# The second softmax's turns: from TensorE transposes of 128 by 128 to VectorE transposes in blocks of 32 by 32

### Which function is being tuned?

```python
def sm_attn(qq, kk, vv):
    s = scale * np.matmul(qq, kk.transpose(0, 1, 3, 2))
    s = s - np.max(s, axis=-1, keepdims=True)
    a = np.exp(s)
    a = a / (np.sum(a, axis=-1, keepdims=True) + 1e-09)
    return np.matmul(a, vv)
p_packed = sm_attn(p, k, v)               # batch 8, heads 8, 32 x 64
out = sm_attn(q, p_packed, p_packed)      # 576 x 64 per head
...
g = x @ w_gate                            # x: 4608 x 512, d_ff 1536
x = (g * (1.0 / (1.0 + np.exp(-g))) * (x @ w_val)) @ w_out
h = x @ w_in                              # d_ff 2048
g = np.where(h >= 1, h, np.where(h <= -1, 0.0, (h + 1) ** 2 / 4.0))
return g @ w_out2
```

### Which lines change?

Four TensorE transposes to the token-major layout ("back") and four back again ("turn2") per 256 tokens, with ScalarE's copies to SBUF and out of PSUM, are replaced by VectorE's transpose, which turns each block of 32 by 32 in itself. 32 tokens by 32 packed rows of one head are such a block, so the softmax over the packed rows is along the free dimension after it. The softmax now works on halves of 288 tokens (2 x 9 blocks of 32 on 128 partitions: 128x576) in place of 256, 256 and 64 tokens. The multiply by the reciprocals is VectorE's in place of GpSimd's. Maximum, subtraction and exponential now run in place in SBUF. The turned weights are written to `a_raw`, from which ScalarE cuts the high part and GpSimd the low part (VectorE for the very first half).

```diff
-                elif name == "back":
-                    x, g = args
-                    ps = take(j)
-                    q.wait_ge("s2_kept", 4 * x + (2 if g == 0 else 4))
-                    for c, at in enumerate(tiles_of(g)):
-                        for par in range(2):
-                            to = (2 * c + par) * P
-                            done = e.transpose(ps[:, to:to + P], s2T[par][:, at:at + P], ident[:, :])
-                    done.then_inc(sems["back"], 1)
-                elif name == "turn2":
...
-                            done = e.transpose(ps[:, to:to + P], a[:, of:of + P], ident[:, :])
-                    done.then_inc(sems["turned2"], 1)
...
+                elif name == "tokens_up":
+                    x, h = args
+                    k = 2 * x + h
+                    q.wait_ge("at_kept", 2 * k - 2)
+                    q.wait_ge("s2", k + 1)
+                    for par in range(2):
+                        e.transpose(a2[h][:, par * NSQ:(par + 1) * NSQ, :].rearrange("p b m -> p (b m)"),
+                                    bank[(scored_in[k] + par) % NBANK][:, 0:HALF]).then_inc(sems["tokens_up"], 1)
+                elif name == "center2":
...
+                    e.tensor_reduce(stat[:, 0, 0:2 * NSQ], a2[h][:, :, :], AX.X, ALU.max).then_inc(sems["max2"], 1)
                     q.wait_ge("max2", k + 1)
...
+                    e.tensor_tensor(a2[h][:, :, :], a2[h][:, :, :],
+                                    stat[:, 0, 0:2 * NSQ, None].broadcast_to([P, 2 * NSQ, M]), ALU.subtract
                                     ).then_inc(sems["centered2"], 1)
                 elif name == "norm2":
...
+                    q.wait_ge("recip2", 3 * k + 3)
+                    e.tensor_tensor(a2[h][:, :, :], a2[h][:, :, :],
+                                    stat[:, 2, :, None].broadcast_to([P, 2 * NSQ, M]), ALU.mult
+                                    ).then_inc(sems["a_ready"], 1)
+                elif name == "tokens_down":
+                    x, h = args
+                    k = 2 * x + h
+                    q.wait_ge("gate_val", 2 * SLOTS * (x - 1))
+                    q.wait_ge("a_ready", k + 1)
+                    for par in range(2):
+                        e.transpose(a_raw[x % 2][:, par, h * HALF:(h + 1) * HALF],
+                                    a2[h][:, par * NSQ:(par + 1) * NSQ, :].rearrange("p b m -> p (b m)")
+                                    ).then_inc(sems["at_kept"], 1)
```

The places of the steps in a round of 24 slots, before and after (the VectorE steps are now put behind everything else in their slot):

```diff
-                                  (6, "pack_T", 0), (7, "scores2", 0), (8, "scores2", 1), (10, "back", 0),
-                                  (11, "exp2", 0), (12, "norm2", 0), (14, "back", 1), (14, "turn2", 0), (15, "exp2", 1),
-                                  (16, "norm2", 1), (16, "back", 2), (17, "exp2", 2), (18, "norm2", 2),
-                                  (18, "turn2", 1), (20, "turn2", 2)):
+                                  (6, "pack_T", 0), (8, "scores2", 0), (10, "scores2", 1), (13, "exp2", 0), (17, "exp2", 1)):
...
-            at[19].append(("cut_a", x, 0))
-            at[21].append(("cut_a", x, 1))
+            at[17].append(("cut_a", x, 0))
+            at[22].append(("cut_a", x, 1))
...
+        if r < B - 1:
+            for slot, name, h in ((8, "tokens_up", 0), (10, "tokens_up", 1), (12, "center2", 0), (14, "norm2", 0),
+                                  (15, "tokens_down", 0), (16, "center2", 1), (18, "norm2", 1), (20, "tokens_down", 1)):
+                at[slot].append((name, r + 1, h))
```

More of the change, by code:

```diff
@@ L33 @@
 NBANK = 4
-GROUPS = -(-KT // 2)
+SQ = 32
+NSQ = HALF // SQ
 OVER = S - P
@@ L92, in stage @@
     def stage(self, name, x, g=0):
-        k, k2 = 2 * x + g, GROUPS * x + g
+        k = 2 * x + g
         banks = {
@@ L98, in stage @@
             "pack_T": (("pp_ready", x + 1),),
-            "scores2": (("s2_kept", 2 * k + 1), ("s2_kept", 2 * k + 2)),
-            "back": (("centered2", k2 + 1),),
-            "turn2": (("a_lo", k2 + 1),) if x == 0 else (("at_kept", k2 + 1 - GROUPS),),
+            "scores2": (("tokens_up", 2 * k + 1), ("tokens_up", 2 * k + 2)),
         }
@@ L132, in head @@
         put("load_q", 1)
-        stage("back", 0, 0)
+        put("tokens_up", 0, 0), put("center2", 0, 0), put("exp2", 0, 0)
+        put("tokens_up", 0, 1), put("norm2", 0, 0)
         put("mix_wy", 0, 0), put("mix_wy", 0, 1)
-        stage("exp2", 0, 0), stage("back", 0, 1)
-        stage("exp2", 0, 1), stage("norm2", 0, 0), stage("norm2", 0, 1)
+        put("center2", 0, 1)
         self.build()
-        stage("back", 0, 2), stage("turn2", 0, 0), stage("exp2", 0, 2), put("cut_a", 0, 0)
-        stage("norm2", 0, 2), stage("turn2", 0, 1)
-        put("cut_a", 0, 1)
+        put("exp2", 0, 1), put("tokens_down", 0, 0), put("cut_a", 0, 0)
+        put("norm2", 0, 1), put("tokens_down", 0, 1), put("cut_a", 0, 1)
     def plan(self, r):
@@ L191, in plan @@
         if r == 0:
-            at[0][:0] = ("turn2", 0, 2), ("cut_a", 0, 2)
             at[0] += ("mix_wy", 0, 2), ("mix_wy", 0, 3)
@@ L246, in round @@
         at, behind = self.plan(r), self.behind(r)
-        banked = ("scores1", "soft1", "exp1", "turn1", "recip1", "pack", "pack_T", "scores2", "back", "exp2", "norm2", "turn2")
+        banked = ("scores1", "soft1", "exp1", "turn1", "recip1", "pack", "pack_T", "scores2")
         for slot in range(SLOTS):
@@ L362, in ramp @@
             self.unit(q, k)
-SEMS = ("s1 s1_kept max1 exp1 recip1 turned1 w_kept pack packed pack_T pp_ready s2 s2_kept back max2 centered2 exp2 "
-        "recip2 a_ready turned2 at_kept built g_hi g_lo a_hi a_lo gate_val tanh silu y_ready "
+SEMS = ("s1 s1_kept max1 exp1 recip1 turned1 w_kept pack packed pack_T pp_ready s2 tokens_up max2 centered2 exp2 "
+        "recip2 a_ready at_kept built g_hi g_lo a_hi a_lo gate_val tanh silu y_ready "
         "mixed_y yh yl product_y kept_y sum_y const k_in0 k_in1 q_in0 q_in1 p_in0 p_in1 v_in w_raw0 w_raw1 x3_0 x3_1 x3_2 "
@@ L410, in program @@
         wi_raw = right("wi_raw", [P, 2, KM, P], F32, two)
-        a2 = [right(f"a2{n}", [P, 2 * H, M], F32, two) for n in range(2)]
+        two.enter_context(nc.sbuf_tensor("upper_gap", [P, 4 * H * M], F32, side="right"))
         x3 = [right(f"x3_{n}", [P, KM, HALF], F32, two) for n in range(3)]
@@ L419, in program @@
         wT = [right(f"wT{n}", [P, KT, P], F32, two) for n in range(2)]
-        s2T = [right(f"s2T{n}", [P, S], F32, two) for n in range(2)]
-        a2.append(right("a22", [P, 2 * H, M], F32, two))
+        a2 = [right(f"a2{n}", [P, 2 * NSQ, M], F32, two) for n in range(2)]
         ident = sb("ident", [P, P], F32, one)
@@ L426, in program @@
         stat1 = ring("stat1", 2, [P, 8], F32, one)
-        stat2 = ring("stat2", 3, [P, 3, 2 * H], F32, one)
+        stat2 = ring("stat2", 2, [P, 3, 24], F32, one)
         w_raw = ring("w_raw", 2, [P, NP, 2, BC], F32, one)
@@ L465, in program @@
             tiles.append(x)
-        turned_in = [j for name, *_, j in order.steps if name == "turn2"]
+        scored_in = [j for name, *_, j in order.steps if name == "scores2"]
         last = order.last_banks % NBANK
@@ L555, in attention_done @@
             q.wait_ge("turned1", 4 * B)
[L556 to L561, removed]
+            q.wait_ge("at_kept", 4 * B)
         def tensor(e):
@@ L672, in tensor @@
                         ps = take(j + w)
-                        q.wait_ge("a_lo", GROUPS + HALVES * (r - 1) + n + 1 if r else 2 + n)
+                        q.wait_ge("a_lo", HALVES * r + n + 1)
                         q.wait_ge("g_lo", 2 * i + 2)
@@ L776, in scalar @@
                                      ).then_inc(sems["w_kept"], 1)
-                elif name == "scores2":
+                elif name == "exp2":
                     x, h = args
[L779 to L800, removed]
+                    q.wait_ge("centered2", 2 * x + h + 1)
+                    e.activation(a2[h][:, :, :], a2[h][:, :, :], ACT.Exp, scale=SCALE).then_inc(sems["exp2"], 1)
                 elif name == "cut_wy":
@@ L818, in scalar @@
                                      ).then_inc(sems["g_hi"], 1)
-                elif name == "cut_a" and args[0]:
+                elif name == "cut_a":
                     x, n = args
                     q.wait_ge("gate_val", 2 * SLOTS * (x - 1))
-                    q.wait_ge("at_kept", GROUPS * (x - 1) + 2 + n)
+                    q.wait_ge("at_kept", 4 * x + 2 * n + 2)
                     tokens = slice(n * HALF, (n + 1) * HALF)
@@ L947, in vector @@
                                   ).then_inc(sems["pp_ready"], 1)
[L948 to L956, removed]
+                elif name == "tokens_up":
[8 more added lines that the diff above has]
+                    x, h = args
+                    k, stat = 2 * x + h, stat2[h]
+                    q.wait_ge("tokens_up", 2 * k + 2)
+                    q.wait_ge("a_ready", k - 1)
+                    e.tensor_reduce(stat[:, 0, 0:2 * NSQ], a2[h][:, :, :], AX.X, ALU.max).then_inc(sems["max2"], 1)
```

(32 more changed lines are left out.)

### What does the profiler show before the change?

The page is one execution under the profiler, slowest core; times in us unless marked ns, Lnnn a source line. Parts: engine busy times, 40 slices in busy tenths (PEclk is TensorE's granted clock), DMA queues, the critical chain, the costliest instruction groups (busy, mean ns, idle before and its releaser), DMA issues.

```text
span 1488.5 us, 26411 instructions
## 1 busy us (share of the span) xinstructions
PE 1463.9 (98%) x10232; PEld 1310.3 (88%) x10232; DVE 850.7 (57%) x1593; ACT 783.4 (53%) x1608; POOL 782.1 (53%) x836
## 2 busy tenths in 40 slices
PE   5999999999999999999999999999999999999999
PEld 3888898989889898998988989898898889898887
DVE  3898777879878786988633433342352343334222
ACT  3655545454544545445455654565564565546554
POOL 2667776666666665777545434344343343343342
PEclk9999999999999999999999999999999999999999
DMA  8778999889888887796564354354345336334341
GB/s 307 263 274 300 330 314 294 273 252 327 258 285 282 284 292 245 248 315 218 166 222 135 128 184 136 113 184 147 101 136 197 100 108 225 100 127 164 99 142 50
DMA packets 162765, 309.75 MB, mean 208 GB/s; under 512 B 14161, under 2 KB 102225, under 8 KB 162641
## 3 DMA queue, kind: packets, MB, share of 16 engines
q0 software_dynamic: 48240, 163.34, 33.9%
q1 hardware_dynamic: 114400, 144.72, 29.0%
HBM read 263.45 MB, written 44.56 MB: 207 GB/s over the span
## 4 chain that ended last, share of the span: by engine, by line
PE 95%; DVE 3%; ACT 1%; DMA 1%; issue 0%; SPq 0%; DVEq 0%; ACTq 0%
PE bank L577 88%; PE bank L661 3%; DVE yl_raw L997 1%; PE bank L628 1%; PE bank L611 1%; PE bank L591 1%; PE bank L638 1%; PE bank L649 1%; PE bank L600 1%; DMA k_in<-kT 0%; DVE xl L1057 0%; DVE g_lo L977 0%; DVE yl_raw L983 0%; DVE x L1016 0%; DVE yl_raw L987 0%
## 5 line engine op out<-in xcount | busy, mean ns | idle before, releaser
L1193 POOL TENSOR_TENSOR g3l<-g3l_raw,g3h 128x384 fp32r<-128x384 f32 x192 | 198.9, 1036 | 430.0 <-ACT g3h L897 429.7
L1068 DVE TENSOR_TENSOR total<-bank,kept 128x384 f32<-128x384 f32 x192 | 107.0, 557 | 468.7 <-PE bank L577 242.7
L1148 POOL TENSOR_TENSOR yl<-yl_raw,yh 128x576 fp32r<-128x576 f32 x168 | 243.5, 1450 | 135.9 <-ACT yh L839 135.1
L577 PE MATMUL bank<-yh,wy 128*128 128x288 f32 x1344 | 304.5, 302 | 2.3 <-DVE x L1008 1.3
L577 PEld LDWEIGHTS bank<-yh,wy 128*128 128x128 f32 x1344 | 224.6, 188 | 29.5 <-issue 27.9
L577 PE MATMUL bank<-a_hi,g_hi 128*128 128x288 f32 x768 | 230.1, 300 | 3.7 <-DVE a_lo L1041 1.9
L577 PE MATMUL bank<-wo3h,g3l 128*128 128x512 f32 x576 | 227.8, 396 | 0.0
L577 PE MATMUL bank<-xh,wi_lo 128*128 128x384 f32 x672 | 227.4, 338 | 0.0
L577 PE MATMUL bank<-xh,wi_hi 128*128 128x384 f32 x672 | 227.3, 338 | 0.0
L577 PE MATMUL bank<-wo3h,g3h 128*128 128x512 f32 x576 | 226.9, 394 | 0.0
L577 PE MATMUL bank<-xl,wi_hi 128*128 128x384 f32 x672 | 226.9, 338 | 0.0
(11 more groups left out here) (98 smaller groups left out, 2617.5 us busy)
## 6 DMA issues: line engine op xcount, KB each, us to landing
wy<-wy_scratch POOLq DMA_DIRECT2D x147, 512.0 KB, 5.1
w_raw<-w_gate SPq DMA_DIRECT2D x48, 512.0 KB, 4.9
w_raw<-w_val SPq DMA_DIRECT2D x48, 512.0 KB, 6.4
wi_hi<-w_scratch POOLq DMA_DIRECT2D x47, 512.0 KB, 4.0
wi_lo<-w_scratch POOLq DMA_DIRECT2D x47, 512.0 KB, 4.7
wi_hi<-w_scratch POOLq DMA_DIRECT2D x47, 384.0 KB, 5.5
wi_lo<-w_scratch POOLq DMA_DIRECT2D x47, 384.0 KB, 6.0
wy_scratch<-wy SPq DMA_DIRECT2D x21, 512.0 KB, 6.4
```

The lines of the kernel that those rows point to most:

```text
L577: done = e.matmul(out, a, b, start=first and c == 0, stop=last and c == n - 1, skip_group_check=again)
L1068: e.tensor_tensor(total[t % 2][:, :], sums[k != 1][:, 0:TT], kept[(0, 2, 1, 3)[k]][:, :], ALU.add).then_inc(sems["sum"], 1)
L1148: e.tensor_tensor(yl[c][:, :, :], y[c][:, :, :], yh[c][:, :, :].bitcast(F32), ALU.subtract).then_inc(sems["yl"], 1)
L1193: e.tensor_tensor(gl[t % GR][:, :], ramp_raw[t % GR][:, :], gh[t % GR][:, :].bitcast(F32), ALU.subtract).then_inc(sems["gl"], 1)
```

### How long did it take before?

| | |
|---|---|
| median of 3 runs | 1489.02 us (1487.88 to 1489.13) |
| profiled execution, its own time | 1490.39 us |
| its span in the trace | 1488.5 us |
| PE busy | 1463.9 us (98%) |
| DVE busy | 850.7 us (57%) |
| ACT busy | 783.4 us (53%) |
| POOL busy | 782.1 us (53%) |
| granted TensorE clock, mean | 0.998 |

### What was expected?

The prediction took TensorE to bound the kernel, busy 98% of the span. Its terms, -23.5 for removed transposes, +1.5 in the opening and +4 of new waits, gave -18, so 1471 us, range 1464 to 1486.

### Faster or slower?

The kernel now needs 1.0% more time.

The changed kernel takes 1503.83 us (median of 4 runs, 1502.4 to 1505.68); the kernel before took 1488.45 us beside it (median of 4, 1487.53 to 1489.13). The ratio is 1.0104, with a 95% interval from 1.0087 to 1.0122: the change makes the kernel 15 us slower. The profiled execution took 1502.4 us, its span is 1500.6 us.

A forecast was written before the change was run, and what follows sets the result against it.

The forecast's parts named there:

- 5.6 us more: VectorE's added work per batch: four reductions, four 128x576 two-operand passes, small ones and eight transposes in place of 7 us.
- 140 x 0.1675 is 23.5 us: TensorE, seven batches after the first: 140 transposes removed at 0.1675 us apiece, shortening the run by 23.5 us.
- Some 1.5 us more: Opening, where the path runs through VectorE: the new softmax work before the first hidden matmul lengthens it by 1.5 us.
- 0.6 us of new waits per round: TensorE in the rounds: some banks freed late, as VectorE serves in order; 0.6 us a round, 4 us in all.
- The way to the other side: New 128x576 passes at 1642 ns, VectorE about 95% busy, TensorE waiting 4 us a round: near 1495 us; slower 0.09.
- The round: VectorE's load in a round: busy 86 of 105 us before, about 92 of 102 after the change.
- VectorE's block transposes: Block transposes on VectorE: perhaps 0.45 us each, like the 128x288 operations; eight per batch take 3.6 us.

### Why was the prediction wrong?

The forecast was 1471 us, from 1464 to 1486, as a gain of 23.5 us on TensorE, less 1.5 us for a longer opening and 4 us of new waits in the rounds. Measured: 1503.8 against 1488.45.

**The main cause.** The subtraction of the maxima and the multiply by the reciprocals became VectorE passes with both operands in SBUF, and such a pass stands still for as long as a GpSimd pass that reads SBUF runs. They took up to 2.86 and 2.24 us in place of 0.76, in a stretch of 15 us in each round in which VectorE's queue has no pause, and TensorE waits at its end: 2.4 us at one place and 3.4 us in all in a round of 88.97. With GpSimd's cuts and mixes replaced by fills in both kernels, the change gains 7.0 us (1481.92 to 1474.94 us) and the 2.4 us wait is absent; with them it loses 15.4. Cut to 32 of 576 columns, the subtraction still took 2.29 us beside a GpSimd pair of 2.54 us. The Trainium skill says the same in its page "SBUF — State Buffer", section "SBUF: two separate sides": the read and write ports that VectorE and GpSimd share are taken exclusively, for the whole instruction, by a VectorE operation with two SBUF inputs or by a GpSimd operation, and the two-input form is blocked only by a GpSimd operation that reads SBUF. The traces agree on three points: the 2.29 us of the short pass, 0.692 us without spread where one operand was in PSUM, and 0.757 to 0.759 us for all 16 multiplies beside fills that only write. That VectorE holds up GpSimd in turn wasn't measured.

How much of the 3.4 us is due to the subtraction and the multiply alone isn't isolated. No run has a time for the direct test, the same passes with one operand in PSUM: a kernel with the maxima and reciprocals in unused columns of PSUM banks let VectorE write a bank while nothing ordered it behind TensorE's writes to that bank, and it has no time.

**It isn't the sum of collisions, but their place.** VectorE also mixes y, the output of the gated layer, with both operands in SBUF. These passes had 136.4 us in the kernel before, where 96 free ones of 0.757 take 72.7: some 64 us were lost to collisions already (one pass took 3.02 us), and TensorE had no wait on record from 245 to 665 us. In the changed kernel they take 116.3 us and the 32 new passes 45.9 in place of 24.2: 65 us together. VectorE's busy time in a round rose only from 70.2 to 73.7 us, and 5.6 us more had been forecast. What changed is that the collisions now fall into a full queue ahead of a fold that TensorE needs. It took both: collisions with the old queue gave no such wait, and the new queue with fills kept only the 0.3 us one. How the queue is ordered wasn't varied by itself.

**Term by term.**

- *"140 x 0.1675 is 23.5 us" less on TensorE: right in sign, mis-sized.* The row's busy time counts more than the transposes hold up their neighbours. With GpSimd's cuts and mixes replaced by fills in both kernels a round fell by 1.45 us with 0.3 us of new wait in it, so the 20 transposes were worth about 1.8 us a round, not 3.35; over seven rounds about 12 us. The chain of the kernel before passes through the same 20 in 2.6 us, and was the better thing to read.
- *"Some 1.5 us more" in the opening: wrong in sign.* The first hidden product began at 28.6 us in place of 30.6. Three of the four wide passes ran there at 0.76 us and one at 1.11, where 1.2 had been taken.
- *"0.6 us of new waits per round": the step that failed.* It was 3.4 us (2.4, 0.7 and 0.3). The mean of 1.3 us of a 128x576 row was taken for what the pass needs; it is 0.757 us plus collisions, and a mean says nothing of what one pass in the wrong place costs.
- *The way to the other side* came near (passes at the slower rows' 1.64 us, a fuller VectorE, 4 us of waits a round, 1495 us), without the cause of the slow passes, and slower had 9 chances in 100. With the transposes mis-sized by 11 us it comes to about 1506.
- *The round.* The forecast read windows of 105 us as rounds; a round was 87.32 us. VectorE was busy for 80% of it, and that was no guard.
- *The multiply on VectorE*: its share isn't set. With it alone put back on GpSimd the kernel took 1502.94 us. The round fell from 88.97 to 87.54 us at full clock, but GpSimd's own cut of y now came late, and the granted clock was 0.98 in more windows; a round with such a piece at 1.2 GHz took 89.07 us.
- *VectorE's block transposes* are as cheap as was forecast (0.45 us for 128x288). Four of eight per batch cut to 32 columns left the kernel at 1504.69 us.

The 11.1 us by which the last packing product came later (575.1 to 586.2 us) are made of 1.65 us in each of the last four intervals between rounds, 6.6 us, and 4.5 us in what lies ahead. Part of those 4.5 us is the clock. The granted clock was 0.51 from 107.0 to 110.5 us and from 182.1 to 185.6 us in the changed kernel, where it was 1.00 before. With the multiply put back on GpSimd, one such piece made a round 1.5 us longer at the same waits (89.07 in place of 87.54 us), so an estimate for the two is 3 us. The other part is the first round: its waits are 6.7 us from 47 to 140 us, against 1.8 before. Whether the new waits bring these pieces about isn't shown.

### What carries over to other kernels?

Before a pass moves to VectorE, or from a PSUM operand to SBUF, look at its form and not only at its length: two SBUF operands next to a busy GpSimd have a least time and a most time that differ by the length of GpSimd's passes. The view of a line with least, median and most shows it in the kernel before; price the pass at its most where VectorE's queue is full ahead of something that the bounding engine needs. And price removed TensorE work by the chain, not by the busy column, since its matmuls overlap.

### What did the runs show of the hardware?

- A VectorE pass with two SBUF operands takes 0.757 us for 128x576 float32 when alone, and waits out a GpSimd pass that reads, whatever its own length (2.29 us for 32 columns).
- A fill by GpSimd (0.58 us for 128x576) holds none of the y passes up: 0.749 to 0.761 us for all 96 of them in the kernel before with fills.
- One-operand arithmetic over 18 columns in SBUF was held up too: 0.176 us at the least and 1.38 at the most in the changed kernel, 0.175 to 0.177 us with the fills.
- A block transpose from PSUM to SBUF and one from SBUF to SBUF take the same time, 0.46 and 0.45 us for 128x288.
- From 447.0 to 450.4 us TensorE's granted clock was 0.51, the 1.2 GHz level, in the kernel with the multiply on GpSimd. The round with it took 89.07 us, the round before it, with equal waits, 87.54.
